# Where VectorE rounds the second MLP's weights in the last tile of the first MLP

## The chip, the cores and the metric

One Trainium2 chip, one of its cores. The metric is the device time of one execution in microseconds (us); lower is better. Time before the change: median 1006.71 us of 3 runs (1005.19 to 1007.15).

## The reference

A recurrence over 768 tokens, for 4 batches and 8 heads of 48 channels, gives `x` of 3072 tokens by 384. Two MLPs follow, both 384 to 2048 to 384, in fp32:

```python
h = x @ w_in                        # first MLP
sp = np.log1p(np.exp(h))            # h itself above 20
x = (h * np.tanh(sp)) @ w_out
h = np.maximum(x @ moe2_w_in, 0.0)  # second MLP
out = h * h @ moe2_w_out
```

## The kernel before

**Numbers in two parts.** A matrix product in fp32 precision is made of three products of a cheaper type: each operand is kept as its *rounded* part and its *rest* (the value less the rounded part), and rounded by rounded, rounded by rest and rest by rounded are summed. So weights, tokens (`x_sb`) and hidden values (`g_sb`) each need a cast (the rounding) and then a subtraction (the rest).

**Tiles and steps.** The tokens come in 6 tiles of 512. Each MLP takes a tile through 16 steps, one for each slice of 128 hidden channels. An *up step* (L1031 to L1044) is nine matmuls from `x_sb` and `w_sb` into the PSUM bank `h_ps[f % 2]`. A *down step* (L1046 to L1077) is nine from `g_sb` and `w_sb` into the three banks `acc`: six with the rounded part of g (L1054), then, after a wait for its rest, three with the rest (L1058). The first MLP's tiles are numbered 0 to 5 and the second's 6 to 11; (6,0) is step 0 of tile 6, the second MLP's first.

**The first MLP in groups.** Steps run in four groups of 4. In its tile loop, iteration i does the up steps of group i + 1 and then the down steps of group i, so the up steps run one group ahead; in the last iteration they are those of the next tile's group 0. ScalarE makes silu and tanh of each up step (L527, L528), loads another table, makes arctan and sin (L534, L540), loads the first table back, and rounds g (`round_g`, L508). VectorE makes the product of each step (`gated`, L820) between the sin and the table load's end, and the rests of g (`rest_g`, L828) behind the rounding. The recurrence of later tiles runs between; in the last tile (5) it is over.

**The second MLP in steps.** Each step does up step f + 4 and then down step f. ScalarE makes the relu (L566) and rounds the g of the step before; VectorE multiplies relu by h (`squared`, L837); GpSimd makes the rest of g (`rest_g`, L406). Up step t waits for product t − 2, which frees its PSUM bank; product t waits for the rest of g of t − 4.

**The second weights.** There is one `w_sb` for both MLPs. While the last tile of the first MLP uses up the down half of a slice, the slice can be overwritten. SP loads 16 slices of 128x768 into the ring (L304), which has 6 slots; from slice 6 on a load waits for the rest of the slice six before it. VectorE rounds a slice (`round_w2`, L746) when it has landed and the last tile's down step of the same number is done:

```python
def round_w2(f):
    s = f % W2STAGE
    dve.wait_ge(w2_in[s], 16 * (f // W2STAGE + 1))
    dve.wait_ge(down, FT * (TILES - 1) + f + 1)
    nc.vector.tensor_copy(w_sb[:, 0, f, :], ...).then_inc(w_round, 1)
```

GpSimd then makes its rest (`split_weights`, L393 to L399, counted by `w_rest_pool`): slices 0 to 3, 4 to 7 and 8 to 11 in iterations 1, 2 and 3 of the last tile, all ahead of its first rest of g of tile 6; slices 12 to 15 alternate with the rests of g (6,0) to (6,3) (L478 to L481). Every engine works through its own instructions in order.

**The handover.** The second MLP's tokens are the first's result, `x2_sb`. In iterations 0, 1 and 2 of the last tile VectorE rounds one third of tile 6's tokens (`round_x2`, L843) and makes its rest (`rest_x2`, L848, counted by `x2_rest`). TensorE's up step (6,0) waits for `w_rest_pool` at 13 (12 of the first weights and one of the second) and for `x2_rest` at 3.

In VectorE's tile loop (`mlp1_tile`, L886 to L929) an iteration of the last tile was in this order: products, rests of g (none in iteration 3, where the products are the squared ones of tile 6), four casts of second weights (none in iteration 0), round and rest of x2 (none in iteration 3).

Of the kernel before, what the change touches and what calls it, by code (L numbers as in the profile page):

```python
# [38 lines left out]
GROUP = 4  # L39
# [14 lines left out]
def build(nc, loads, w_rows, u_rows, natural, weights1, weights2, out, stepped):  # L54
    with ExitStack() as ctx:
# [146 lines left out]
        def banks(j, u):  # L202

            b, p = divmod(u, PAIRS)
            first, second, y = a_ps, b_ps, y_ps
            if isinstance(j, int) and j == 0:
                if u % 2:
                    first, second = acc[0], acc[1]  # L210
                if b % 2:
                    y = acc[2]
            kv0 = CHUNK + 2 * HD * (u % 2)
            return [first[:, 0:CHUNK], second[:, 0:CHUNK]], first[:, kv0:kv0 + 2 * HD], y
# [6 lines left out]
        def batch_after(j, b):  # L221

            return (j, b + 1) if b < BATCH - 1 else (j + 1, 0)

        def batch_at(j, i):

            now = (j + 1, i + 2) if i < 2 else (j + 2, i - 2)
            passed = (j + 1, i + 1) if i < 3 else (j + 2, 0)  # L230
            if last_tile(j):
                return None, None
            if last_tile(j + 1) and i >= 2:
                return None, passed if i == 2 else None
            return now, passed
# [7 lines left out]
        def last_tile(j):  # L243
            return isinstance(j, int) and j == TILES - 1
# [3 lines left out]
        def keeps_state(j, u):  # L248
            return not last_tile(j) or u < AHEAD
# [446 lines left out]
        def _(dve):  # L696
# [45 lines left out]
# [4 lines that stand above are left out]
                nc.vector.tensor_copy(w_sb[:, 0, f, :], w2_stage[:, s * WCOLS:(s + 1) * WCOLS]).then_inc(w_round, 1)  # L746

            def make_hats(j, b):
                wait_loaded(dve, j, b)
                rt = loaded(j, b)[:, RT0:RT0 + PAIRS * CHUNK].rearrange("p (a t) -> p a t", a=PAIRS)  # L750
                kt = loaded(j, b)[:, KT0:KT0 + PAIRS * CHUNK].rearrange("p (a t) -> p a t", a=PAIRS)
                nc.vector.tensor_tensor(rt, rt, pw_sb[:, :, 0:CHUNK], ALU.mult)
                nc.vector.tensor_tensor(kt, kt, pi_sb[:, :, :], ALU.mult).then_inc(hats, 1)

            def diag_sum(j, b):
                n = BATCH * j + b
                dve.wait_ge(rku, n + 1)
                if not (isinstance(n, int) and n == 0):

                    dve.wait_ge(dv, n)  # L760
                nc.vector.tensor_reduce(du_sb[:, :], dq_sb[:, :].rearrange("p (h d) -> p h d", h=HEADS),
                                        AX.X, ALU.add).then_inc(du, 1)

            def take_y(j, b):
                n = BATCH * j + b
                dve.wait_ge(av, PAIRS * (n + 1))
                dve.wait_ge(dv, n + 1)
                if not is_start(n):

                    dve.wait_ge(y_t, n)  # L770
                nc.vector.tensor_tensor(y_sb[:, :], banks(j, b * PAIRS)[2][:, 0:DM], dv_sb[:, :],  # L771
                                        ALU.add).then_inc(y_done, 1)

            def rest_x(j, b):
                dve.wait_ge(x_round, BATCH * j + b + 1)
                cols = slice(b * CHUNK, (b + 1) * CHUNK)
                nc.vector.tensor_tensor(x_tile(j, 1)[:, :, :, cols], y_parts(j, b).unsqueeze(1),
                                        x_tile(j, 0)[:, :, :, cols].bitcast(F32),
                                        ALU.subtract).then_inc(x_rest, 1)

            def mask_scores(j, u):
                n = UNITS * j + u
                dve.wait_ge(unit, n + 1)
                if not (isinstance(n, int) and n < 2):

                    dve.wait_ge(av, n - 1)
                for i in range(2):
                    op = nc.vector.tensor_tensor(at_sb[:, u % 2, i, :], banks(j, u)[0][i], mask[:, :], ALU.mult)  # L788
                op.then_inc(masked, 1)

            def update_state(j, u):
                b, p = divmod(u, PAIRS)
                n = UNITS * j + u
                if not (isinstance(j, int) and j == 0):

                    dve.wait_ge(av, n + 1)
                kv = banks(j, u)[1]
                for i in range(2):
                    rows, cols = slice(HPAD * i, HPAD * i + HD), slice(HD * i, HD * (i + 1))
                    nc.vector.scalar_tensor_tensor(  # L800
                        out=st_sb[rows, b, p, cols], in0=st_sb[rows, b, p, cols],
                        scalar=pw_sb[rows, p, CHUNK:CHUNK + 1], in1=kv[rows, cols],
                        op0=ALU.mult, op1=ALU.add).then_inc(state, 1)
# [11 lines left out]
            def gated(j, f):  # L815

                t = FT * j + f
                i = f % GROUP
                dve.wait_ge(sine, t + 1)
                nc.vector.scalar_tensor_tensor(out=c_sb[:, i, :], in0=t_sb[:, i, :], scalar=ROOT_HALF,  # L820
                                               in1=c_sb[:, i, :], op0=ALU.add, op1=ALU.mult).then_inc(act_done, 1)
# [9 lines left out]
            def squared(j, f):  # L831

                t = FT * j + f
                i = f % GROUP
                dve.wait_ge(relu, t + 1 - FT * TILES)
                dve.wait_ge(g_rest, t - GROUP + 1)
                nc.vector.scalar_tensor_tensor(out=c_sb[:, i, :], in0=h_ps[f % 2][:, :], scalar=0.0,  # L837
                                               in1=t_sb[:, i, :], op0=ALU.max, op1=ALU.mult).then_inc(act_done, 1)
# [47 lines left out]
            def mlp1_tile(j):  # L886
                for i in range(GROUPS):

                    now, passed = batch_at(j, i)
                    tile, group = (j, i + 1) if i < GROUPS - 1 else (j + 1, 0)  # L890
                    following = batch_after(*now) if now and not (last_tile(now[0]) and now[1] == BATCH - 1) else None
                    units = [(now[0], PAIRS * now[1] + p) for p in range(PAIRS)] if now else None
                    if passed:
                        rest_x(*passed)
                    if now:
                        mask_scores(*units[0])
                        mask_scores(*units[1])
                        if keeps_state(*units[0]):
                            update_state(*units[0])
                    if following:  # L900
                        make_hats(*following)
                    if now:
                        mask_scores(*units[2])
                        if keeps_state(*units[1]):
                            update_state(*units[1])
                    for f in range(GROUP * group, GROUP * (group + 1)):
                        if last_tile(j) and tile is not j:
                            squared(tile, f)
                        else:
                            gated(tile, f)  # L910
                    if now:
                        mask_scores(*units[3])
                        if keeps_state(*units[2]):
                            update_state(*units[2])
                    if following:
                        diag_sum(*following)
                    if now:
                        if keeps_state(*units[3]):
                            update_state(*units[3])
                        take_y(*now)  # L920
                    if not (last_tile(j) and tile is not j):
                        for f in range(GROUP * group, GROUP * (group + 1)):
                            rest_g(tile, f)
                    if last_tile(j) and i:
                        for m in range(GROUP):
                            round_w2(GROUP * (i - 1) + m)
                    if last_tile(j) and i < KT:
                        round_x2(TILES, i, 0)
                        rest_x2(TILES, i, 0)  # L929

            with dve.Fori(0, TILES - 2) as j:
                mlp1_tile(j)
# [268 lines left out]
```

## Time and profile before

| | |
|---|---|
| median of 3 runs | 1006.71 us |
| the profiled execution, its own time | 998.74 us |
| its span | 997.0 us |
| granted TensorE clock, mean | 0.986 |
| TensorE matmuls busy | 963.6 us (97%) |
| ScalarE busy | 484.9 us (49%) |
| VectorE busy | 410.5 us (41%) |
| GpSimd busy | 289.4 us (29%) |

All durations that follow come from the one profiled execution. PE is TensorE, DVE is VectorE, ACT is ScalarE, POOL is GpSimd. In a timeline row stand the start, the duration, the engine, the line of the kernel, the operation, output and input, and how many of them were merged into the row; in brackets how long the engine was idle before it, and what the profile takes for the releaser. Durations of neighbours can overlap by some hundredths of a us. A granted clock of 1.00 is 2.4 GHz and 0.50 is 1.2 GHz.

### The profile page before, as it was taken

The page shows a single profiled execution, that of the slowest core. Times are in us where ns is not written, and L with a number is a line of the kernel's source. Part 1 is how long each engine was busy: PE and PEld are TensorE (multiplying, and loading weights), DVE is VectorE, ACT ScalarE, POOL GpSimd, SP SyncE. Part 2 cuts the span into 40 slices and gives each one's busy share as a digit, 9 for nine tenths or more (in the row PEclk, how much of TensorE's full clock was granted, in tenths as well). Part 3 has the DMA queues.
Part 4 walks back from the last instruction along what each step waited for, and adds up shares of the span by engine and source line. Part 5 has one row for each costly group of instructions (what it writes and reads, how often), then busy time and mean ns, then how long its engine had stood idle before and what let it go on. Part 6 is the DMA issues. An engine that isn't in the chain of part 4 may idle for free.

```text
span 997.0 us, 13385 instructions
## 1 busy us (share of the span) xinstructions
PE 963.6 (97%) x4642; PEld 791.5 (79%) x4642; DVE 410.5 (41%) x828; ACT 484.9 (49%) x815; POOL 289.4 (29%) x232
## 2 busy tenths in 40 slices
PE   6889999999999999999999968999999999999998
PEld 5767888888888888888887856788888888888887
DVE  7945555555554555555424543311212212113111
ACT  2244666655666676566688732323333333333322
POOL 6634521112122111111000336533333333333332
PEclk9997999999999999999999988999999999999999
DMA  7521111111211111111110121000000000000000
GB/s 305 194 91 53 48 48 48 47 47 53 89 48 47 47 47 47 47 47 48 45 51 0 48 80 32 1 1 32 0 32 0 0 32 0 0 32 0 32 1 32
DMA packets 9535, 46.20 MB, mean 46 GB/s; under 512 B 1184, under 2 KB 1312, under 8 KB 6432
## 3 DMA queue, kind: packets, MB, share of 16 engines
q1 hardware_dynamic: 9504, 45.82, 12.8%
q8 instruction: 16, 0.26, 0.1%
q14 instruction: 15, 0.12, 0.0%
HBM read 41.09 MB, written 4.72 MB: 46 GB/s over the span
## 4 chain that ended last, share of the span: by engine, by line
PE 90%; DVE 3%; ACT 3%; POOL 2%; issue 2%; DMA 1%; SPq 0%; DVEq 0%; POOLq 0%; ACTq 0%
PE acc L1054 25%; PE h L1041 13%; PE h L1043 13%; PE h L1042 13%; PE acc L1058 12%; PE y_ps L1023 4%; PE a_ps L995 4%; PE a_ps L999 3%; PE y_ps L1018 2%; POOL w_sb L398 1%; PE y_ps L971 1%; ACT hidden L534 1%; DMA ring<-loads 1%; POOL g_sb L406 1%; DVE g_sb L828 0%
## 5 line engine op out<-in xcount | busy, mean ns | idle before, releaser
L1054 PE MATMUL acc<-g_sb,w_sb 128*128 128x512 f32 x1152 | 300.8, 396 | 0.0
L1054 PEld LDWEIGHTS acc<-g_sb,w_sb 128*128 128x128 f32 x1152 | 211.0, 188 | 41.7
L1041 PE MATMUL h<-x_sb,w_sb 128*128 (+1 forms) x576 | 231.2, 401 | 9.2 <-POOL w_sb L398 7.5
L1042 PE MATMUL h<-x_sb,w_sb 128*128 (+1 forms) x576 | 226.6, 393 | 0.0
L1043 PE MATMUL h<-x_sb,w_sb 128*128 (+1 forms) x576 | 226.5, 393 | 0.0
L406 POOL TENSOR_TENSOR g_sb<-hidden,g_sb 128x512 fp32r<-128x512 f32 x96 | 123.4, 1287 | 241.1 <-ACT g_sb L508 241.1
L837 DVE SCALAR_TENSOR_TENSOR hidden<-h,hidden 128x512 f32<-128x512 f32 x96 | 66.5, 692 | 302.1 <-ACT hidden L566 284.4
L566 ACT ACTIVATE hidden<-h 128x512 f32<-128x512 f32 x96 | 57.4, 598 | 267.8 <-PE h L1043 267.8
L1058 PE MATMUL acc<-g_sb,w_sb 128*128 128x512 f32 x576 | 163.5, 392 | 4.6 <-POOL g_sb L406 4.3
L508 ACT ACTIVATE g_sb<-hidden 128x512 fp32r<-128x512 f32 x192 | 117.7, 626 | 83.0 <-PE acc L1058 47.4
L1041 PEld LDWEIGHTS h<-x_sb,w_sb 128*128 128x128 f32 x576 | 109.9, 191 | 31.8 <-POOL w_sb L398 7.9
L1058 PEld LDWEIGHTS acc<-g_sb,w_sb 128*128 128x128 f32 x576 | 108.2, 188 | 29.1 <-POOL g_sb L406 6.0
L1043 PEld LDWEIGHTS h<-x_sb,w_sb 128*128 128x128 f32 x576 | 109.6, 190 | 23.8
L1042 PEld LDWEIGHTS h<-x_sb,w_sb 128*128 128x128 f32 x576 | 109.9, 191 | 21.6
L527 ACT ACTIVATE hidden<-h 128x512 f32<-128x512 f32 x96 | 57.5, 599 | 104.1 <-PE h L1043 88.7
L438 POOL TENSOR_TENSOR dv_sb<-ring,du_sb 128x384 f32<-128x384 f32 x22 | 23.9, 1087 | 267.7 <-DVE y_sb L771 266.9
L788 DVE TENSOR_TENSOR at_sb<-a_ps,mask 128x128 f32<-128x128 f32 x88 | 25.6, 291 | 147.4 <-PE a_ps L999 130.4
L820 DVE SCALAR_TENSOR_TENSOR hidden<-hidden 128x512 f32<-128x512 f32 x96 | 59.9, 687 | 39.6 <-ACT hidden L540 39.1
L828 DVE TENSOR_TENSOR g_sb<-hidden,g_sb 128x512 fp32r<-128x512 f32 x96 | 70.6, 795 | 5.0 <-ACT g_sb L508 5.0
L398 POOL TENSOR_TENSOR w_sb<-ring,w_sb 128x768 fp32r<-128x768 f32 x16 | 32.7, 2064 | 116.6 <-DVE w_sb L746 116.6
L528 ACT ACTIVATE hidden<-h 128x512 f32<-128x512 f32 x96 | 57.0, 594 | 0.0
L534 ACT ACTIVATE hidden<-hidden 128x512 f32<-128x512 f32 x96 | 52.6, 619 | 0.3
(116 smaller groups left out, 931.9 us busy)
## 6 DMA issues: line engine op xcount, KB each, us to landing
ring<-loads SPq DMA_DIRECT2D x22, 1152.0 KB, 5.2
x_sb<-weights SPq DMA_DIRECT2D x16, 384.0 KB, 6.1
ring<-weights SPq DMA_DIRECT2D x16, 384.0 KB, 3.3
out<-x_sb SPq DMA_DIRECT2D x5, 768.0 KB, 3.3
hidden<-loads SPq DMA_DIRECT2D x1, 1152.0 KB, 9.1
x_sb<-loads SPq DMA_DIRECT2D x1, 1152.0 KB, 11.1
out<-ring SPq DMA_DIRECT2D x3, 256.0 KB, 2.1
u_sb<-u_rows SPq DMA_DIRECT2D x1, 192.0 KB, 2.7
```

Of the source, the lines that this page charges most:

```text
L406: nc.gpsimd.tensor_tensor(g_sb[:, i, 1, :], c_sb[:, i, :], g_sb[:, i, 0, :].bitcast(F32), ALU.subtract).then_inc(g_rest, 1)
L508: nc.scalar.activation(g_sb[:, i, 0, :], c_sb[:, i, :], ACT.Copy).then_inc(g_round, 1)
L527: nc.scalar.activation(c_sb[:, i, :], h_ps[f % 2][:, :], ACT.Silu)
L534: nc.scalar.activation(t_sb[:, i, :], t_sb[:, i, :], ACT.Arctan, scale=-0.5, bias=0.5).then_inc(angle, 1)
L820: nc.vector.scalar_tensor_tensor(out=c_sb[:, i, :], in0=t_sb[:, i, :], scalar=ROOT_HALF, in1=c_sb[:, i, :], op0=ALU.add, op1=ALU.mult).the ...
L828: nc.vector.tensor_tensor(g_sb[:, i, 1, :], c_sb[:, i, :], g_sb[:, i, 0, :].bitcast(F32), ALU.subtract).then_inc(g_rest, 1)
L837: nc.vector.scalar_tensor_tensor(out=c_sb[:, i, :], in0=h_ps[f % 2][:, :], scalar=0.0, in1=t_sb[:, i, :], op0=ALU.max, op1=ALU.mult).then_ ...
L1041: nc.tensor.matmul(h_ps[i][:, :], wt[0], xs[0], start=k == 0, stop=False)
L1042: nc.tensor.matmul(h_ps[i][:, :], wt[0], xs[1], start=False, stop=False)
L1043: op = nc.tensor.matmul(h_ps[i][:, :], wt[1], xs[0], start=False, stop=k == KT - 1)
L1054: nc.tensor.matmul(acc[c][:, :], w_sb[:, part, f, DM + c * P:DM + (c + 1) * P], g_sb[:, i, 0, :], start=f == 0 and part == 0, stop=False)
L1058: return nc.tensor.matmul(acc[c][:, :], w_sb[:, 0, f, DM + c * P:DM + (c + 1) * P], g_sb[:, i, 1, :], start=False, stop=f == FT - 1)
```

## The change

In the last tile of the first MLP, iterations 1 to 3 of VectorE's loop issue their four `round_w2` ahead of the products in place of behind the rests of g. The instructions and their waits are the same; no other engine's program changes.

```diff
@@ -903,6 +903,9 @@
                         mask_scores(*units[2])
                         if keeps_state(*units[1]):
                             update_state(*units[1])
+                    if last_tile(j) and i:
+                        for m in range(GROUP):
+                            round_w2(GROUP * (i - 1) + m)
                     for f in range(GROUP * group, GROUP * (group + 1)):
                         if last_tile(j) and tile is not j:
                             squared(tile, f)
@@ -921,9 +924,6 @@
                     if not (last_tile(j) and tile is not j):
                         for f in range(GROUP * group, GROUP * (group + 1)):
                             rest_g(tile, f)
-                    if last_tile(j) and i:
-                        for m in range(GROUP):
-                            round_w2(GROUP * (i - 1) + m)
                     if last_tile(j) and i < KT:
                         round_x2(TILES, i, 0)
                         rest_x2(TILES, i, 0)
```

## Rows read from the trace of the kernel before

**Rows 1.** Stages: length, busy us of PE, PEld, DVE, ACT, POOL, granted clock, DMA.

```profile
577.00:632.00 55.00, 42.87 (x169) 34.07 (x169) 20.15 (x27) 13.36 (x24) 32.85 (x19) 0.88 0.15 44
632.00:800.00 168.00, 168.00 (x743) 139.11 (x742) 39.09 (x50) 53.69 (x97) 54.34 (x43) 1.00 0.02 10
```

**Rows 2.** Timeline of PE, 540 to 632 us.

```profile
576.23 0.84 PE L1058 MATMUL acc<-g_sb,w_sb 128*128 128x512 f32 x3
584.62 0.77 PE L1041 MATMUL h<-x_sb,w_sb 128*128 128x512 f32 x1 [7.55 <-POOL w_sb L398]
...
602.55 0.39 PE L1041 MATMUL h<-x_sb,w_sb 128*128 x1
...
610.45 1.65 PE L1058 MATMUL acc<-g_sb,w_sb 128*128 128x512 f32 x3 [4.34 <-POOL g_sb L406]
611.90 0.63 PE L1041 MATMUL h<-x_sb,w_sb 128*128 x1
...
617.51 0.39 PE L1041 MATMUL h<-x_sb,w_sb 128*128 x1
...
621.63 0.40 PE L1041 MATMUL h<-x_sb,w_sb 128*128 x1
...
630.63 0.40 PE L1041 MATMUL h<-x_sb,w_sb 128*128 x1
```

**Rows 3.** Timeline of POOL, 540 to 632 us.

```profile
564.39 8.27 POOL L398 TENSOR_TENSOR w_sb<-ring,w_sb 128x768 fp32r<-128x768 f32 x4 [90.14 <-DVE w_sb L746]
580.71 9.07 POOL L398 TENSOR_TENSOR w_sb<-ring,w_sb 128x768 fp32r<-128x768 f32 x4 [8.05 <-DVE w_sb L746]
...
611.80 1.82 POOL L398 TENSOR_TENSOR w_sb<-ring,w_sb 128x768 fp32r<-128x768 f32 x1 [1.41 <-DVE w_sb L746]
613.59 1.28 POOL L406 TENSOR_TENSOR g_sb<-hidden,g_sb 128x512 fp32r<-128x512 f32 x1
```

**Rows 4.** Timeline of DVE, 540 to 632 us.

```profile
547.83 0.69 DVE L848 TENSOR_TENSOR x_sb<-x_sb 128x512 fp32r<-128x512 f32 x1
557.77 2.50 DVE L820 SCALAR_TENSOR_TENSOR hidden<-hidden 128x512 f32<-128x512 f32 x4 [9.25 <-ACT hidden L540]
...
574.09 2.50 DVE L820 SCALAR_TENSOR_TENSOR hidden<-hidden 128x512 f32<-128x512 f32 x4 [0.88 <-ACT hidden L540]
...
580.01 1.96 DVE L746 CAST w_sb<-ring 128x768 fp32r<-128x768 f32 x4
581.89 0.42 DVE L843 CAST x_sb<-x_sb 128x512 fp32r<-128x512 f32 x1
582.35 2.17 DVE L848 TENSOR_TENSOR x_sb<-x_sb 128x512 fp32r<-128x512 f32 x1
589.08 0.69 DVE L837 SCALAR_TENSOR_TENSOR hidden<-h,hidden 128x512 f32<-128x512 f32 x1 [4.56 <-ACT hidden L566]
...
600.49 5.26 DVE L746 CAST w_sb<-ring 128x768 fp32r<-128x768 f32 x4
610.50 0.69 DVE L837 SCALAR_TENSOR_TENSOR hidden<-h,hidden 128x512 f32<-128x512 f32 x1 [4.75 <-POOL g_sb L406]
```

**Rows 5.** The chain that ended last, 576 to 612 us (start, duration, what).

```profile
609.18 1.23 POOL g_sb L406
610.45 1.65 PE acc L1058 x3
```

**Rows 6.** Timeline of ACT, 540 to 632 us.

```profile
576.94 2.19 ACT L508 ACTIVATE g_sb<-hidden 128x512 fp32r<-128x512 f32 x4
...
596.69 0.63 ACT L508 ACTIVATE g_sb<-hidden 128x512 fp32r<-128x512 f32 x1 [5.58 <-PE acc L1058]
```

**Rows 7.** Busy time by slices of 1 us (columns as in rows 1).

```profile
581.00:582.00 1.00, 0.00 (x0) 0.00 (x0) 1.00 (x4) 0.00 (x0) 1.00 (x1) 0.51 0.00 0
...
587.00:588.00 1.00, 1.00 (x4) 0.79 (x3) 0.00 (x0) 0.00 (x0) 1.00 (x2) 0.58 0.74 141
```

**Rows 8.** DMA issues, from the page (KB in each issue, us to landing).

```profile
ring<-weights SPq DMA_DIRECT2D x16, 384.0 KB, 3.3
```

## The prediction

> **What bounds the kernel now.** I read the busy time by stages first, then TensorE's timeline in the stage that stands out, the timelines of the engines that it waits for, and the chain of waits. TensorE is the bound: from 632 to 800 us it is busy for 168.00 of 168 us with 743 matmuls, 0.226 us each, and a step of the second MLP (nine up, nine down) takes 18 times that, 4.07 us; the starts of the rows give 4.09, which I use. Between 577 and 632 us, where the first MLP hands over to the second, it is busy for only 42.87 of 55 us, at a mean granted clock of 0.88 [rows 1]. Only there can a change of VectorE's order pay.
>
> Two gaps make up the loss. **Gap A** runs from the last down step of group 2, whose last matmuls end at 577.07 us, to 584.62, when up step (6,0) starts (tile 6 is the second MLP's first). **Gap B** runs from 606.1 to 610.45, inside down step (6,0) [rows 2].
>
> The timeline names GpSimd's weight rest (L398) as gap A's releaser, in brackets [rows 2]. The code says otherwise. Up step (6,0) waits for 13 rests of GpSimd: 12 of the first weights and one of the second, which is the first of the four begun at 564.39. They were all over by 572.66 [rows 3]. What it also waits for is `x2_rest` = 3, counted by the third rest of x2 (L848), which ends at 582.35 + 2.17 = 584.52, and TensorE starts 0.10 us later [rows 2, 4]. That rest is late for two reasons: four casts of second weights (L746, 1.96 us) stand ahead of its round on VectorE, and the cast releases GpSimd onto rests that then overlap it. It takes 2.17 us where the same line took 0.69 beside an idle GpSimd [rows 4].
>
> Gap B is a queue on GpSimd. `round_g(6,0)` is long past, but GpSimd must first do the weight rests 8 to 11. Their casts stand behind the four squared products, so they begin at 600.49, GpSimd works until 609.18, then does the rest of g, and TensorE resumes at 610.45: the chain of waits runs through all of it [rows 2, 4, 5].
>
> **The change, part by part.** No instruction is added or removed: three groups of four casts move within VectorE's queue. GpSimd's rests and SP's loads are issued in the same order but are released earlier. GpSimd's queue between them is empty in this tile, as it has no batches left.
>
> *Casts 0 to 3* now follow the first rest of x2, ending at 547.83 + 0.69 = 548.52. Their wait, down steps 0 to 3, is met: TensorE leaves group 2 at 577.07 and works in groups of 16.32 us (574.09 less 557.77), so it left group 1 at 560.75 and group 0 at 544.4. So they run from 548.5 for 1.96 to 5.26 us, the two ends measured [rows 4], and GpSimd's four rests from 549.2 for 8.27 to 9.07 us [rows 3], to 557.5 or 558.3. Gated products start at 557.77 [rows 4]. Cost: nothing; ScalarE's table load, below, hides the 0.5 us.
>
> *Casts 4 to 7* follow the second round and rest of x2. Without GpSimd beside them these take 0.42 + 0.69 us [rows 4] from about 563.7, so the casts start at 564.8, by which time down steps 4 to 7 are done (560.75). GpSimd starts 0.7 later and ends between 573.8 and 574.6. The gated products are due at 574.09 [rows 4]. Here is the first collision that the old order did not have: products that read two SBUF tiles, with GpSimd still on its last rest for up to 0.5 us. What hides it is ScalarE's table load: the rounding of g starts at 576.94, 2.16 us after the first product ends [rows 4, 6]. Cost: nothing, and up to 0.5 us if that cover were gone.
>
> *The third round and rest of x2* now come right after the rests of g, at 580.01, in the place of the casts, and GpSimd is idle. They end at 580.01 + 0.45 + 0.69 = 581.15 (0.45 is the distance of their starts), against 584.52. TensorE starts at 581.26 in place of 584.62. **Saved: 3.36 us.** In the old run the clock had already fallen to 1.2 GHz in the 581 to 582 us slice and came back in the one from 587 [rows 7]. The new gap is still 4.2 us, about as long as gap B (4.34), after which the matmuls were slow too [rows 2]. I therefore keep the whole slow stretch, seven matmuls of 0.43 us in place of 0.23, 1.4 us.
>
> *Casts 8 to 11* now stand ahead of the squared products. They start at 581.15 and end, if contended as at 600.49, at 586.4. Product (6,0) started at 589.08 [rows 4] behind ScalarE's relu, so 3.36 earlier it would be due at 585.7, and it runs at 586.4 to 587.1. Behind it on VectorE are the other products, and up step (6,2) waits for it; that step is due at 581.26 + 4.1 (nine matmuls, seven of them slow) + 2.05 (nine fast) = 587.4. Cover of 0.3 us, so cost nothing; with it gone, 1 us per us. GpSimd is on weight rests meanwhile, but the product at 589.08 took its usual 0.69 us while GpSimd worked until 589.78 [rows 3, 4]. The loads: weights 10 and 11 are loaded when rests 4 and 5 free their slots (567.6 and 569.6), and landing takes 3.3 us [rows 8], well ahead of 582.
>
> *Gap B.* GpSimd ends rest 11 between 590.1 and 590.9. `round_g(6,0)` came at 596.69 [rows 6] and now comes at 593.3, so the rest of g is done at 595.3 and down step (6,0), due at 601.2, never waits. Old distance from up step (6,4) to (6,5): 611.90 − 602.55 = 9.35 us; new 4.09. **Saved: 5.26 us.** The step after it was slow from the fallen clock: 617.51 − 611.90 = 5.61 us against 4.09 [rows 2]. **Saved: 1.52 us.**
>
> *What is late next.* The last four casts (12 to 15) stay behind products (6,4) to (6,7), in a loop: product, cast, weight rest, rest of g, next product. From the old rows: product to weight rest 1.30 us, to rest of g 1.79, to its end 1.28 [rows 3, 4]. New: up step (6,4) ends at 601.24, relu, product at 602.14, weight rest 603.44, rest of g (6,1) 605.23 to 606.51. TensorE wants it at 606.68: no wait. Then the loop's own period, 4.50 us (630.63 − 621.63 over two steps), rules. The old run did the step from 617.51 to 621.63 in 4.12 because gap B and the clock had made TensorE late [rows 2]. The new one takes 4.50. **Lost: 0.38 us.** The two steps after it are 4.50 in both.
>
> Sum: 3.36 + 5.26 + 1.52 − 0.38 = **9.76 us**. The profiled execution took 998.74 us (span 997.0, so 1.7 around it), giving 989.0. The median shown, 1006.71, is 8.0 us above it, for a reason that one trace cannot show. I take the same ratio: 1006.71 × (1 − 9.76/998.74) = **996.9 us**.
>
> *A rule against the trace.* The rows keep the clock up until about 4 us into gap A [rows 7], and matmuls are slow after both gaps [rows 2]. The Trainium skill, "TensorE: Matmul & The Clock Gate", section "Part 1: The HAM clock gate", says that the gate's watch runs free and is not aligned with the kernel. By it, a 4.2 us gap may end before the fall in some executions; that is rival 1's case. That the old trace agrees, I cannot tell from two falls.
>
> **Rivals.**
> 1. *The clock stays up through the shortened gap.* Then up steps (6,0) and (6,1) end 1.4 to 2.0 us earlier, and (6,2) meets product (6,0). With slow casts (5.26) the product ends at 587.1 and only 0.3 us is won. With the quick pattern (1.96) the whole 1.4 is: gain 11.2 us, 995.5. For it: the fall came 4 us after TensorE stopped, nearly as long as the new gap. Against: after gap B, no longer than the new gap, matmuls were slow [rows 2]. Chance 0.10.
> 2. *Products and casts block each other.* If GpSimd's rests 8 to 11 hold up the squared products by one rest each (about 2 us) for the two they overlap, up steps (6,2) and (6,3) wait up to 4 us: gain 5.8, 1000.9. Against: the 0.69 us at 589.08. For: rests of x2 did stretch. Chance 0.12.
> 3. *The wait only moves.* If gap B were set by something else than GpSimd's queue, or the loop of the last four casts ran late from the start, most of the gain would go: 1005 to 1007. Against: the rows tie 609.18 to 610.45 [rows 2, 5]. Chance 0.04.
> 4. *Slower: VectorE blocks in front.* Its queue is in order. A cast ahead of the products waits for its weight's landing; if weight 11 lands late, every product, relu and up step stands behind it. Place: casts 8 to 11, at 581. It decides from 9.76 us beyond 586, a landing some 25 us after issue against 3.3 [rows 8]; at 12 us of extra wait the time is about 1009. Chance 0.06.
>
> **How the numbers follow.** Forecast: 0.68, with its own range of 995.0 to 998.5. The range for 8 in 10 takes in rivals 1 and 2: 994.6 to 1000.9. Within 0.2%, some 2 us, a measurement of this kernel cannot be told from no change. Faster by more than that: forecast, rivals 1 and 2, 0.90; within 0.2%: 0.04; slower: 0.06.
>
> **What would show it.** Right: L746 in three groups of four near 548.5, 564.8 and 581; the third L848 at 0.69 us; TensorE idle about 4.2 us and starting near 581.3; no idle of TensorE near 603 and GpSimd's first rest of g near 594; four steps on, the same rows as before, 9.8 us earlier; one fall of the clock, not two; three steps of about 4.5 us after up step (6,6). Wrong: L837 longer than 0.69; the cast of weight 8 waiting for a load; a gap of TensorE in front of up step (6,2); the first gap still ending at 584.6.

## The result and the profile after

The changed kernel took 990.98 us (median of 4 runs, 990.33 to 992.03), the kernel before 1005.95 us (4 runs, 1004.71 to 1007.15): 0.9852 of the time, 95% interval 0.9835 to 0.9869, so 15.0 us less. The forecast was 996.9 us with a range of 994.6 to 1000.9, so some 9.8 us less. The direction was right; the gain is 1.5 times the forecast, and the measured time is outside the range.

The profiled execution of the changed kernel took 992.03 us (span 990.3). Timeline of VectorE (DVE), where the changed order is to be seen:

```profile
549.54 0.69 DVE L848 TENSOR_TENSOR x_sb<-x_sb 128x512 fp32r<-128x512 f32 x1
550.15 5.27 DVE L746 CAST w_sb<-ring 128x768 fp32r<-128x768 f32 x4
559.48 2.50 DVE L820 SCALAR_TENSOR_TENSOR hidden<-hidden 128x512 f32<-128x512 f32 x4 [4.07 <-ACT hidden L540]
...
566.47 5.27 DVE L746 CAST w_sb<-ring 128x768 fp32r<-128x768 f32 x4
575.80 2.50 DVE L820 SCALAR_TENSOR_TENSOR hidden<-hidden 128x512 f32<-128x512 f32 x4 [4.07 <-ACT hidden L540]
579.31 2.50 DVE L828 TENSOR_TENSOR g_sb<-hidden,g_sb 128x512 fp32r<-128x512 f32 x4 [1.01 <-ACT g_sb L508]
581.73 0.42 DVE L843 CAST x_sb<-x_sb 128x512 fp32r<-128x512 f32 x1
582.18 0.69 DVE L848 TENSOR_TENSOR x_sb<-x_sb 128x512 fp32r<-128x512 f32 x1
582.79 5.21 DVE L746 CAST w_sb<-ring 128x768 fp32r<-128x768 f32 x4
587.92 0.68 DVE L837 SCALAR_TENSOR_TENSOR hidden<-h,hidden 128x512 f32<-128x512 f32 x1
```

The casts stand in three groups of four, in idle time: VectorE still waits 4.07 us for ScalarE before each group of gated products. The third rest of x2 takes 0.69 us, not 2.17 [rows 4]. This whole trace is 1.71 us later than the first one at this point; the last matmuls of group 2 end at 578.78, not 577.07 [rows 2].

Timeline of GpSimd (POOL):

```profile
567.17 8.08 POOL L398 TENSOR_TENSOR w_sb<-ring,w_sb 128x768 fp32r<-128x768 f32 x4 [8.24 <-DVE w_sb L746]
583.48 8.00 POOL L398 TENSOR_TENSOR w_sb<-ring,w_sb 128x768 fp32r<-128x768 f32 x4 [8.24 <-DVE w_sb L746]
597.14 1.29 POOL L406 TENSOR_TENSOR g_sb<-hidden,g_sb 128x512 fp32r<-128x512 f32 x1 [5.65 <-ACT g_sb L508]
```

GpSimd has finished weight rests 8 to 11 (the second of these rows) at 591.5 and waits 5.65 us for ScalarE before its first rest of g. Before, that rest waited for GpSimd, which was busy with the weights until 609.18 [rows 5]. Timeline of TensorE (PE):

```profile
577.94 0.84 PE L1058 MATMUL acc<-g_sb,w_sb 128*128 128x512 f32 x3
582.97 0.76 PE L1041 MATMUL h<-x_sb,w_sb 128*128 128x512 f32 x1 [4.19 <-issue]
...
602.23 0.39 PE L1041 MATMUL h<-x_sb,w_sb 128*128 x1
...
606.30 0.39 PE L1041 MATMUL h<-x_sb,w_sb 128*128 x1
...
610.42 0.40 PE L1041 MATMUL h<-x_sb,w_sb 128*128 x1
...
614.93 0.39 PE L1041 MATMUL h<-x_sb,w_sb 128*128 x1
```

Gap A is 4.19 us long in place of 7.55, gap B is gone (602.23 to 606.30 is 4.07 us, against 9.35), and 610.42 to 614.93 is the first of three steps of 4.50. The stages and slices of 1 us:

```profile
577.00:632.00 55.00, 50.44 (x206) 40.07 (x205) 19.40 (x29) 17.80 (x31) 27.24 (x18) 0.94 0.07 20
...
582.00:583.00 1.00, 0.03 (x1) 0.06 (x1) 0.97 (x3) 0.00 (x0) 0.00 (x0) 0.59 0.00 0
588.00:589.00 1.00, 1.00 (x4) 0.79 (x3) 0.59 (x1) 0.00 (x0) 1.00 (x1) 0.50 0.53 77
```

TensorE is busy for 50.44 of the 55 us in which it was busy for 42.87 [rows 1]. The clock fell once, but it was still at 1.2 GHz in the slice from 588: some 6 us of slow matmuls (fourteen), not the 3 us (seven) after gap A in the first trace.

One thing did not fit. Trace against trace the change is worth 998.74 − 992.03 = 6.7 us, median against median 15.0 us. The first trace of before was 8 us below its own median, and the trace of after is the slowest of its four runs. So the experiments begin with the kernel before.

### The profile page after: what moved, and what is told of

Read it like the earlier page. It is cut to its first block, busy times and chain, and to the rows that moved or that the text cites. A ratio compares the mean times of both kernels' runs of the same rounds, so it can differ in the third digit from the quotient of the medians.

```text
span 990.3 us, 13385 instructions
## 1 busy us (share of the span) xinstructions
PE 962.7 (97%) x4642; PEld 791.0 (80%) x4642; DVE 411.1 (42%) x828; ACT 485.0 (49%) x815; POOL 288.6 (29%) x232
## 4 chain that ended last, share of the span: by engine, by line
PE 91%; DVE 3%; ACT 2%; POOL 2%; issue 1%; DMA 1%; SPq 0%; DVEq 0%; POOLq 0%; ACTq 0%
PE acc L1054 26%; PE h L1041 13%; PE h L1043 13%; PE h L1042 13%; PE acc L1058 13%; PE y_ps L1023 4%; PE a_ps L995 4%; PE a_ps L999 3%; PE y_ps L1018 2%; POOL w_sb L398 1%; DMA x_sb<-weights 1%; PE y_ps L971 1%; POOL g_sb L406 1%; ACT hidden L534 0%; DVE w_sb L739 0%
## 5 line engine op out<-in xcount | busy, mean ns | idle before, releaser
L828 DVE TENSOR_TENSOR g_sb<-hidden,g_sb 128x512 fp32r<-128x512 f32 x96 | 74.9, 840 | 5.0 <-ACT g_sb L508 5.0
```

Of the source, the lines that this page charges most:

```text
L828: nc.vector.tensor_tensor(g_sb[:, i, 1, :], c_sb[:, i, :], g_sb[:, i, 0, :].bitcast(F32), ALU.subtract).then_inc(g_rest, 1)
```

## The experiments

Below, theory A says that the first trace of before caught an unusually quick passage of one place (casts 4 to 7 and the x2 work behind them); theory B that the missing us lie elsewhere. "Before" in each comparison is the unchanged kernel on the same chip, 1005.59 us in the first four runs (13 runs) and 1005.80 us in the last four (7 runs).

**The kernel before again, twice.** No edit.

> The kernel before, unchanged, for a second trace. Theory A (the traced execution of before was a lucky one: casts 4 to 7 took 1.96 us, while they and the round and rest of x2 behind them usually meet GpSimd's weight rests, as in the group at 563.7): about 1006 us, and in a trace of about 1006 us the second group of casts takes 5.2 us, the third round of x2 about 2.1 and its rest about 2.2, up step (6,0) starts some 12 us after TensorE stopped, not 7.55. Theory B (the 7 to 8 us between the trace and the other runs lie elsewhere, at the start or in the clock): a trace of about 1006 us has the quick casts, and its extra time in another stage.

> The kernel before once more, for one more trace. Theory A: a total of about 1006 us comes with casts of 5.2 us ahead of the third round of x2, a total of about 999 us with casts of 2 us. Theory B: the total does not go with the length of these casts.

Measured: 1005.78 us (10 runs, 1000.59 to 1007.27; ratio 0.9997, 0.9982 to 1.0012), its trace 1005.52; and 1004.54 us for the other. In the first of these traces VectorE reads:

```profile
581.30 5.17 DVE L746 CAST w_sb<-ring 128x768 fp32r<-128x768 f32 x4
586.39 2.02 DVE L843 CAST x_sb<-x_sb 128x512 fp32r<-128x512 f32 x1
588.45 2.17 DVE L848 TENSOR_TENSOR x_sb<-x_sb 128x512 fp32r<-128x512 f32 x1
595.56 0.69 DVE L837 SCALAR_TENSOR_TENSOR hidden<-h,hidden 128x512 f32<-128x512 f32 x1 [4.95 <-ACT hidden L566]
```

and TensorE:

```profile
590.72 0.77 PE L1041 MATMUL h<-x_sb,w_sb 128*128 128x512 f32 x1 [12.36 <-POOL w_sb L398]
```

From the first of these casts to the end of the rest of x2 it is 9.3 us, where the first trace had 4.5 [rows 4]. Gap A is 12.36 us, not 7.55; the third trace of before has 12.36 too. So two of three traces of before have the long gap, and they are the ones whose total is near the median. One line's instructions, for VectorE's casts and GpSimd's weight rests, in narrow stretches (count; shortest, median and longest in ns; first and last start in us). An instruction is listed in each stretch that it reaches into:

```profile
L746 DVE CAST w_sb<-ring x2: 551/551/551, 581.3 to 581.8; 128x768 fp32r<-128x768 f32 x2
L398 POOL TENSOR_TENSOR w_sb<-ring,w_sb x1: 1982/1982/1982, 582.0 to 582.0; 128x768 fp32r<-128x768 f32 x1
L746 DVE CAST w_sb<-ring x2: 551/1353/2155, 581.8 to 582.2; 128x768 fp32r<-128x768 f32 x2
L398 POOL TENSOR_TENSOR w_sb<-ring,w_sb x2: 1982/2047/2112, 582.0 to 583.9; 128x768 fp32r<-128x768 f32 x2
```

Two casts of 0.55 us pass before GpSimd begins at 582.0; the one that starts at 582.2 takes 2.16 us, and each VectorE operation behind it takes about as long (2.02 to 2.17): from there the two engines take turns, one operation of GpSimd for one of VectorE. In the first trace the same kind of rows, for the stretch from 581.0 to 581.5, reads:

```profile
L746 DVE CAST w_sb<-ring x2: 555/555/555, 581.0 to 581.4; 128x768 fp32r<-128x768 f32 x2
L398 POOL TENSOR_TENSOR w_sb<-ring,w_sb x1: 3254/3254/3254, 580.7 to 580.7; 128x768 fp32r<-128x768 f32 x1
```

There the casts that start at 581.0 and 581.4 stay at 0.55 us although GpSimd's rest has begun at 580.7, and it is that rest that is long, 3.25 us. Theory A holds. Theory B falls: its condition was a long total with quick casts.

**x2 first.** Only the order at an iteration's end. The edits of this run and of the two that follow it are shown against the kernel before; GROUPS is 4, KT is 3 and FT is 16.

```diff
-                    if last_tile(j) and i:
-                        for m in range(GROUP):
-                            round_w2(GROUP * (i - 1) + m)
                     if last_tile(j) and i < KT:
                         round_x2(TILES, i, 0)
                         rest_x2(TILES, i, 0)
+                    if last_tile(j) and i:
+                        for m in range(GROUP):
+                            round_w2(GROUP * (i - 1) + m)
```

> Only the round and rest of x2 are put ahead of the four casts at the end of each iteration; the casts stay behind the products. Gap A shrinks as in the changed kernel, to about 4.2 us; gap B stays at about 4.3 us with its slow clock, worth 6.4 us. Theory A: about 991 + 6.4 = 997.4 us, 8 to 9 us below before. Theory B: only the 3.4 us of the prediction are saved, 1002.5 us.

Measured: 996.92 us (4 runs), ratio 0.9921 (0.9905 to 0.9938), 8.7 us less. Its trace has gap A at 4.19 us and gap B at 4.33:

```profile
581.01 0.77 PE L1041 MATMUL h<-x_sb,w_sb 128*128 128x512 f32 x1 [4.19 <-issue]
...
607.05 1.65 PE L1058 MATMUL acc<-g_sb,w_sb 128*128 128x512 f32 x3 [4.33 <-POOL g_sb L406]
```

The 3.4 us that the prediction put on this part are too few; theory A's 8 to 9 fit.

**Only the last group.** Casts 8 to 11 ahead of the squared products, the others left behind.

```diff
+                    if last_tile(j) and i == GROUPS - 1:
+                        for m in range(GROUP):
+                            round_w2(GROUP * (i - 1) + m)
                     for f in range(GROUP * group, GROUP * (group + 1)):
...
-                    if last_tile(j) and i:
+                    if last_tile(j) and 0 < i < GROUPS - 1:
```

> Only casts 8 to 11 are moved ahead of the squared products; casts 0 to 7 stay at the end of their iterations, ahead of the round and rest of x2. Gap A stays as in before, gap B is gone. Theory A: about 6.4 us below before, 999.5 us. Theory B, with the unseen loss sitting at gap B and its clock: 991 + 3.4, about 994.5 us. GpSimd's rests 4 to 7 may still be under way when casts 8 to 11 come, so the squared product (6,0) can be late by up to 3 us; that would show as a gap of TensorE ahead of up step (6,2).

Measured: 999.12 us (4 runs), ratio 0.9940 (0.9924 to 0.9957), 6.5 us less; gap A 12.37 us, no gap B:

```profile
590.75 0.77 PE L1044 MATMUL h<-x_sb,w_sb 128*128 128x512 f32 x1 [12.37 <-POOL w_sb L398]
```

(Added lines can shift the line numbers here and in the versions below.) The gap ahead of up step (6,2) that had been thought possible did not come. The prediction had 6.4 us for this part. The parts add up: 8.7 + 6.5 = 15.2 against 15.0 for the change.

**No overlap.** The old order, and one wait on GpSimd.

```diff
+                    if last_tile(j) and i == 2:
+                        pool.wait_ge(x2_rest, KT)
                     if last_tile(j) and i:
                         for m in range(GROUP):
                             split_weights(w2_stage, w2_in, FT + GROUP * (i - 1) + m)
```

> The kernel before, with one wait added: GpSimd starts weight rests 4 to 7 only when the third rest of x2 is done, so they cannot run beside casts 4 to 7 or the third round and rest of x2. The order of VectorE is the old one. If those four casts, the round and the rest are slow only because GpSimd's rests overlap them, they take about 2.0, 0.4 and 0.7 us, gap A shrinks from 12.4 to about 6 us, gap B stays, and the time is about 999.5 us, 6 us below before. If the casts are slow for another reason (ring slots, loads landing), gap A stays near 12 us and the time within 1 us of before.

Measured: 998.96 us (4 runs), ratio 0.9931 (0.9913 to 0.9949), 6.8 us less, by adding a wait. VectorE's timeline, and GpSimd's rests 4 to 7:

```profile
581.54 1.96 DVE L748 CAST w_sb<-ring 128x768 fp32r<-128x768 f32 x4
583.41 0.42 DVE L845 CAST x_sb<-x_sb 128x512 fp32r<-128x512 f32 x1
583.87 0.69 DVE L850 TENSOR_TENSOR x_sb<-x_sb 128x512 fp32r<-128x512 f32 x1
```

```profile
584.64 7.19 POOL L398 TENSOR_TENSOR w_sb<-ring,w_sb 128x768 fp32r<-128x768 f32 x4 [10.45 <-DVE x_sb L850]
```

With GpSimd held off, the six operations take 3.02 us in place of 9.3, and gap A is 6.07 us. So what gap A had beyond these 6.07 us came neither from loads nor from ring slots but from GpSimd's rests 4 to 7 running beside VectorE; the 1.9 us between 6.07 and 4.19 are the four quick casts that still stand ahead of the x2 work.

**x2 early.** The changed kernel, with the third part of x2 made in iteration 1.

```diff
-                    if last_tile(j) and i < KT:
+                    if last_tile(j) and i < KT - 1:
                         round_x2(TILES, i, 0)
                         rest_x2(TILES, i, 0)
+                    if last_tile(j) and i == 1:
+                        round_x2(TILES, 2, 0)
+                        rest_x2(TILES, 2, 0)
```

> The changed kernel, with the third round and rest of x2 moved from the end of iteration 2 to the end of iteration 1, so that up step (6,0) waits for nothing; casts 8 to 11 stay ahead of the squared products. Up step (6,0) starts at once. If the casts in front of the products decide (products in order behind them), the gap moves: product (6,0) ends near 587.6, up step (6,2) waits some 5 us for it, and the time is 989 to 991 us, about the changed kernel's. If they do not matter, some 7 us are won, 984 us.

Measured: 990.59 us (4 runs), ratio 0.9853 (0.9835 to 0.9871): the changed kernel's time. Timelines of VectorE and TensorE:

```profile
574.87 2.88 DVE L820 SCALAR_TENSOR_TENSOR hidden<-hidden 128x512 f32<-128x512 f32 x4 [3.01 <-ACT hidden L540]
...
580.79 5.17 DVE L746 CAST w_sb<-ring 128x768 fp32r<-128x768 f32 x4
585.88 1.28 DVE L837 SCALAR_TENSOR_TENSOR hidden<-h,hidden 128x512 f32<-128x512 f32 x2
```

```profile
586.71 0.77 PE L1044 MATMUL h<-x_sb,w_sb 128*128 128x512 f32 x1 [4.79 <-DVE hidden L837]
```

Gap A is gone, and a gap of 4.79 us stands two up steps later, ahead of (6,2), which waits for product (6,0), and that product waits behind the four casts. The wait only moved.

**Casts 8 to 11 behind two products.** As above, and:

```diff
-                    if last_tile(j) and i:
+                    if last_tile(j) and 0 < i < GROUPS - 1:
...
                             squared(tile, f)
+                            if f == 1:
+                                for m in range(GROUP):
+                                    round_w2(2 * GROUP + m)
```

> As the kernel with x2 early, and casts 8 to 11 issued behind the second squared product of tile 6 in place of ahead of the first. No gap of TensorE at the handover, and no slow clock there: 4.2 us of gap and 1.4 to 2.8 us of slow matmuls less than the changed kernel, 984 to 985.5 us. If the gap itself was not what the clock answered to, only 4.2 us less, 986.8 us.

Measured: 984.51 us (4 runs), ratio 0.9790 (0.9772 to 0.9808). TensorE has no gap between the MLPs, and the clock stays at 2.4 GHz there (columns as in rows 1):

```profile
577.00:600.00 23.00, 23.00 (x103) 19.02 (x102) 12.92 (x17) 10.31 (x18) 10.38 (x6) 1.00 0.18 52
```

That is 6.5 us below the changed kernel's 990.98 (both stand against an unchanged kernel of 1005.8 to 1005.95 us): the 4.19 us of gap, and some 2.3 us that fit the slow matmuls behind it.

**Casts 12 to 15 two products earlier**, on top of that.

```diff
                                     round_w2(2 * GROUP + m)
+                            if f > 1:
+                                round_w2(FT - GROUP + f - 2)
...
-                    if isinstance(j, int) and j == TILES and s < GROUP:
-                        round_w2(FT - GROUP + s)
+                    if isinstance(j, int) and j == TILES and s < 2:
+                        round_w2(FT - 2 + s)
```

> As the kernel with casts 8 to 11 behind the second product, and casts 12 to 15 each two squared products earlier (behind products (6,2) to (6,5), not (6,4) to (6,7)), so that GpSimd's weight rest no longer waits for product and cast in each step. The three steps of 4.50 us become 4.09: about 1.2 us less than that kernel, 983 to 984 us. If the period of 4.50 us is GpSimd's own work (1.84 + 1.29 us) and not the loop through VectorE, nothing changes.

Measured: 983.55 us (4 runs, 982.19 to 984.00), ratio 0.9781 (0.9764 to 0.9798), the fastest version here. In its trace every step between up step (6,4), at 593.69, and (6,9), at 614.09, is 4.08 us:

```profile
593.69 0.39 PE L1049 MATMUL h<-x_sb,w_sb 128*128 x1
...
614.09 0.39 PE L1049 MATMUL h<-x_sb,w_sb 128*128 x1
```

So the 4.50 was the loop through VectorE and not GpSimd's own work. The 1.0 us against the version before it is about the expected 1.2. All four times lie below the four of that version (984.25 to 985.09), but by as little as 0.25 us, and the intervals of the two ratios overlap; the trace shows the step, the times alone would not.

## Why the prediction was wrong in size and right in kind

From the starts of up steps in the traces (us; group 2's end, then up steps (6,0), (6,4), (6,5), (6,9)):

| | gap A | (6,0) to (6,4) | (6,4) to (6,5) | (6,5) to (6,9) | sum |
|---|---|---|---|---|---|
| before, first trace | 7.55 | 17.93 | 9.35 | 18.73 | 53.56 |
| before, second trace | 12.36 | 18.38 | 9.34 | 18.96 | 59.04 |
| before, third trace | 12.36 | 18.80 | 9.34 | 19.04 | 59.54 |
| forecast for the change | 4.19 | 17.93 | 4.09 | 17.59 | 43.8 |
| changed | 4.19 | 19.26 | 4.07 | 17.63 | 45.15 |
| x2 first | 4.19 | 18.14 | 9.34 | 18.69 | 50.36 |
| last group | 12.37 | 18.63 | 4.08 | 17.63 | 52.71 |
| no overlap | 6.07 | 18.40 | 9.35 | 18.99 | 52.81 |

- **What bounds it.** Right. Gap A hung on the third rest of x2, not on the weight rest that the profile names. In no overlap GpSimd's rests 4 to 7 began only at 584.64, and TensorE started at 584.66 all the same, 0.10 us after the third rest of x2 (583.87 + 0.69).
- **Third round and rest of x2, 3.36 us saved.** This is the step that failed: the term was mis-sized. Its new side is as forecast (gap A 4.19, rest 0.69 us). But the saving was taken against a gap of 7.55 us, and in the other two traces of before the gap is 12.36: against these it saves 8.17 us. A sign of it stood in the first trace itself, one group earlier:

```profile
563.70 5.26 DVE L746 CAST w_sb<-ring 128x768 fp32r<-128x768 f32 x4
568.88 2.07 DVE L843 CAST x_sb<-x_sb 128x512 fp32r<-128x512 f32 x1
570.98 2.23 DVE L848 TENSOR_TENSOR x_sb<-x_sb 128x512 fp32r<-128x512 f32 x1
```

  The same six operations took 9.51 us there and 4.51 from 580.01 [rows 4]. The prediction used both lengths, 1.96 and 5.26 us, for the casts of the *new* order, and took the old order's gap from the one trace as if it were fixed. It left the 8.0 us between trace and median unexplained and merely scaled its saving with the total. Most of them were this place: 4.8 us of gap, 5.5 with the clock and the steps behind it (59.04 − 53.56).
- **Gap B, 5.26 and 1.52 us less 0.38.** Right: 6.4 forecast, 6.5 measured when that group alone is moved.
- **The slow stretch after gap A.** It was kept at the old length, seven matmuls. It lasted some 6 us instead: (6,0) to (6,4) took 19.26 and not 17.93 us, 1.3 us lost. In x2 first, with the same gap of 4.19 us, it took 18.14; and in two traces of one and the same kernel, before, with the same gap of 12.36 us, 18.38 and 18.80. So this part differs between executions, and the prediction's single value had no spread.
- **Casts ahead of the products.** Free, as forecast, but with some luck: product (6,0) began at 587.92, 0.1 us later than its relu allowed, and was done at 588.60, while up step (6,2) came only at 589.98. The cover of 0.3 us in the prediction rests on 4.1 us for nine matmuls of which seven are slow; with its own 0.43 and 0.23 us that is 3.5 us, and the cover is gone. It was the longer slow stretch that made TensorE late enough. In x2 first, where that stretch was short, product (6,0) behind four casts was done at 586.65 and step (6,2) began at 586.80, with nothing to spare. The larger cover is seen in x2 early: it was gap A itself. With TensorE starting at once, the same casts cost 4.8 us.
- **The bound of 0.5 us on gated products beside GpSimd.** It did not come in the changed kernel (GpSimd ended at 575.25, the products began at 575.80). In x2 early GpSimd worked until 575.39 and the products began at 574.87: the four took 2.88 us in place of 2.50.
- **Rivals.** Rival 1 (the clock stays up) did not come. Rival 2, on the squared product, did not either: 0.68 us beside a busy GpSimd. Rivals 3 and 4 did not come in the change; x2 early is rival 3's kind of case. The case that came, an old gap longer than its trace, was not among them.

Sum against the second trace: 59.04 − 45.15 = 13.9 us, 4.1 more than the forecast's 9.8. The old side was 5.5 us longer than the trace that the forecast used, and the new side 1.35 us longer than forecast (the slow stretch), so the second error hid a part of the first. From up step (6,9) to the end of the span it is 366.4 us in these traces alike, so nothing behind the handover took part. The medians differ by 15.0; the remaining 1.1 us no trace places. The part before the handover scatters by more: group 2 ended at 576.81 to 578.78 us over these traces, latest in that of the changed kernel.

**Open:** what makes the first trace's casts quick. In both traces GpSimd's first rest starts 0.70 us after the first cast; in the quick one VectorE then gets through two more casts and the round of x2 at their short lengths, and GpSimd's rest takes 3.25 us; in the other the next cast already waits. No experiment here tells what decides. Of the ten timed executions of the unchanged kernel in the first experiment, one (1000.59) has a total that such a gap would give; there is no trace of it.

## What to carry to other kernels

When the trace of a kernel is well below its median, look in the trace for the same group of instructions at two durations before crediting a saving: the longer one may be the usual one, and a change that removes the overlap earns it. Work moved ahead of a consumer in an in-order queue is free only as long as that consumer's producer is late; ask again as soon as the gap it hides in is closed. And where VectorE hands work to GpSimd and then goes on with something critical, put the critical part first (x2 first won 8.7 us here), or let GpSimd wait (one added wait won 6.8 us).

## What the hardware showed beside this

Beside GpSimd's weight rests, VectorE's casts from SBUF to SBUF took 2.15 us in place of 0.55, and subtractions of two SBUF tiles 2.17 in place of 0.69, while squared products with one operand in PSUM stayed at 0.68 to 0.69 us. The Trainium skill, "SBUF — State Buffer", section "SBUF: two separate sides", has the two engines share a port pair as an exclusive lock, held for a whole instruction, by VectorE operations in a two-port mode or, against a GpSimd operation that reads SBUF, with two SBUF inputs. This case agrees: whether an operation takes 0.55 or 0.69 us by itself, beside GpSimd it is 1.5 to 1.6 us longer, near the 1.8 us that a weight rest takes alone (7.19 us for four in no overlap). In which mode the casts ran, no trace here shows. What the rows add is that the turns can go either way from the same start: after GpSimd's first rest began, VectorE passed three more operations at their short lengths in one trace, and got one per turn in two.

The clock fell to 1.2 GHz in gaps of 4.2 to 12.4 us, and the slow stretch after TensorE resumed did not grow with the gap: by the granted clock in slices of 1 us it was about 3.2 us after the gap of 7.55 (before, first trace), 6.0 after 4.19 (changed), 3.4 after 4.19 (x2 first), and 4.2 and 5.0 after 12.36 (before, second and third trace).
